# The state update of an attention tile: issued right after the tile's scores and accumulated in the logits' PSUM bank

### What does this kernel compute?

```python
for t in range(S):                                   # linear attention, per batch and head
    cur = einsum('bhd,bhe->bhde', u * k[t], v[t])
    y[t] = einsum('bhd,bhde->bhe', r[t], state + cur)
    state = w * state + einsum('bhd,bhe->bhde', k[t], v[t])
x = y.reshape(3072, 384)
h = x @ w_in                                         # 384 -> 2048
g = where(h >= 1, h, where(h <= -1, 0, (h + 1)**2 / 4))
x = g @ w_out                                        # 2048 -> 384
...                                                  # then top-1 routing by cosine logits over 8 experts,
out = gate * (relu(x @ w1[e]) @ w2[e])               # one expert per token, scaled by its probability
```

### What does the change do?

For the 20 tiles from the fifth on, the update's four matmuls are issued in slot 1, directly after the tile's scores, into the bank `l_ps` in place of `a_ps` bank 0. They no longer wait for `masked`; they wait for the state step of the tile before and, where it applies, for the logits to have left `l_ps`. The output y stays in slot 2 and waits for `masked` as before. VectorE's two state operations stay in slot 3 and read `l_ps`. `make_logits` of a chunk gets a wait for the state step of a tile, and the small turning of the expert embeddings uses columns behind the update's 384 columns of `l_ps`. The first four tiles keep banks and order.

```diff
--- before.py
+++ after.py
@@ -242,6 +242,10 @@
 
         def tile_set(it):
             return first[it] if it < B else set_a
+
+        def state_bank(it):
+
+            return tile_set(it).banks[0] if it < B else l_ps
 
         DIAG_ACT = (0, 1, 2, 4, 5, 6, 7)
         OWN_DVE = (5, 6, 7)
@@ -556,8 +560,8 @@
 
                 def emb_turned():
                     dve.wait_ge(e_turned, 1)
-                    e_link(dve.tensor_copy(en_t[:, :, 0:E], l_ps[:, 0:KD * E].rearrange("p (k e) -> p k e", k=KD)))
-                    e_link(dve.tensor_reduce(n_in_range[:, 0:1], l_ps[0:1, KD * E:KD * E + KD], AX.X, ALU.add))
+                    e_link(dve.tensor_copy(en_t[:, :, 0:E], l_ps[:, HD:HD + KD * E].rearrange("p (k e) -> p k e", k=KD)))
+                    e_link(dve.tensor_reduce(n_in_range[:, 0:1], l_ps[0:1, HD + KD * E:HD + KD * E + KD], AX.X, ALU.add))
                     e_link(dve.tensor_scalar(n_in_range[:, 1:2], n_in_range[:, 0:1], HD - 0.5, None, ALU.is_le))
                     e_link(dve.tensor_copy(wide[:, :], n_in_range[:, 1:2]))
 
@@ -614,10 +618,10 @@
                     if n == 0:
                         dve.wait_ge(stepped, 1)
                         wait(dve, "u_done", it)
-                        raises(dve.tensor_tensor(state[:, b], a.banks[0][:, 0:HD], step, ALU.mult), "stated")
+                        raises(dve.tensor_tensor(state[:, b], state_bank(it)[:, 0:HD], step, ALU.mult), "stated")
                         return
                     wait(dve, "u_done", it)
-                    raises(dve.tensor_tensor(sum_t[:, :], a.banks[0][:, 0:HD], state[:, b], ALU.add), "summed")
+                    raises(dve.tensor_tensor(sum_t[:, :], state_bank(it)[:, 0:HD], state[:, b], ALU.add), "summed")
                     wait(dve, "summed", it - B)
                     wait(dve, "y_done", it)
                     raises(dve.tensor_tensor(state[:, b], sum_t[:, :], step, ALU.mult), "stated")
@@ -776,12 +780,15 @@
                 def update(it):
                     v, a = rkv[:, it % B, 2], tile_set(it)
                     v_here(pe, it)
-                    wait(pe, "masked", it)
                     if it < B:
+                        wait(pe, "masked", it)
                         wait(pe, "k_scaled", it)
+                    else:
+                        wait(pe, "stated", it - 1)
+                        wait(pe, "l_out", it // B - 3 if it % B < 2 else it // B - 2)
                     for pr in range(NPAIR):
                         cols = slice(pr * 2 * D, (pr + 1) * 2 * D)
-                        last = pe.matmul(a.banks[0][:, cols], flat(a.ks[:, 2 * pr:2 * pr + 2]), flat(v)[:, cols],
+                        last = pe.matmul(state_bank(it)[:, cols], flat(a.ks[:, 2 * pr:2 * pr + 2]), flat(v)[:, cols],
                                          start=True, stop=True)
                     raises(last, "u_done")
 
@@ -827,6 +834,8 @@
                         return l_ps[t * GROUP:(t + 1) * GROUP, 0:P]
 
                     wait(pe, "l_out", c - 1)
+                    if c < NC - 2:
+                        wait(pe, "stated", (c + 2) * B + 1)
                     for kk in range(KD):
                         wait(pe, "x_out", c, kk + 1)
                         for t in range(TPC):
@@ -879,8 +888,8 @@
                 def emb_turn():
                     pe.wait_ge(e_step, 2 + NORM_STEPS + 4)
                     for kk in range(KD):
-                        pe.transpose(l_ps[:, kk * E:(kk + 1) * E], e_sb[:, kk * P:(kk + 1) * P], ident[0:E, 0:E])
-                    pe.matmul(l_ps[0:1, KD * E:KD * E + KD], ones[:, 0:1], in_range[:, :], start=True, stop=True).then_inc(e_turned, 1)
+                        pe.transpose(l_ps[:, HD + kk * E:HD + (kk + 1) * E], e_sb[:, kk * P:(kk + 1) * P], ident[0:E, 0:E])
+                    pe.matmul(l_ps[0:1, HD + KD * E:HD + KD * E + KD], ones[:, 0:1], in_range[:, :], start=True, stop=True).then_inc(e_turned, 1)
 
                 for c in range(NC):
                     attn = c < NC - 1
@@ -924,8 +933,8 @@
                                 turn_rk(it)
                             if f % 4 == 1:
                                 scores(it)
+                                update(it)
                             if f % 4 == 2:
-                                update(it)
                                 make_y(it)
                         if c == 0 and f == 13:
                             emb_turn()
```

### What did one profiled run look like?

One profiled execution on the slowest core, in us unless ns is written; L12 is line 12 of the kernel. 1 busy time (PEld: TensorE's weight loads), 2 busy tenths in 40 slices (PEclk: granted clock), 3 DMA queues, 4 the chain that ended last, 5 costly groups with the idle time before them and its releaser, 6 DMA issues. The chain is left out here.

```text
span 797.8 us, 12843 instructions
## 1 busy us (share of the span) xinstructions
PE 736.2 (92%) x4979; PEld 616.6 (77%) x4980; DVE 416.2 (52%) x694; ACT 312.4 (39%) x546; POOL 116.8 (15%) x149
## 2 busy tenths in 40 slices
PE   5789988999999999999999999999359999999995
PEld 4667766788878887788878788888159998999995
DVE  4767775565756564665656563644354322223232
ACT  2465753543454443543454343644333112122120
POOL 7200012022222222012222200000160000000000
PEclk9999999999999999999999999999769999999998
DMA  8891111111121111111110001000350202202021
GB/s 151 217 223 36 31 21 31 50 31 30 30 61 30 30 31 45 45 21 31 30 40 1 2 1 40 1 1 1 120 200 1 80 4 77 80 1 79 0 79 39
DMA packets 88316, 40.36 MB, mean 51 GB/s; under 512 B 77112, under 2 KB 84928, under 8 KB 88256
## 3 DMA queue, kind: packets, MB, share of 16 engines
q1 hardware_dynamic: 86400, 34.61, 17.5%
q10 hardware_dynamic: 1856, 4.93, 1.6%
HBM read 30.10 MB, written 9.44 MB: 50 GB/s over the span
## 5 line engine op out<-in xcount | busy, mean ns | idle before, releaser
L899 PE MATMUL x_ps<-g_p,wout_hi 128*128 128x512 f32 x576 | 187.1, 406 | 10.2 <-DVE wout_lo L654 7.4
L915 PE MATMUL h_ps<-x0T,win_hi 128*128 128x512 f32 x576 | 179.7, 393 | 2.6 <-DVE x0T L629 2.1
L484 ACT ACTIVATE above<-h_ps,minus_one 128x512 f32<-128x512 f32 x96 | 66.0, 688 | 194.4 <-DVE mid L710 193.9
L899 PEld LDWEIGHTS x_ps<-g_p,wout_hi 128*128 128x128 f32 x576 | 104.4, 190 | 39.9 <-issue 13.6
L710 DVE TENSOR_SCALAR mid<-h_ps 128x512 f32<-128x512 f32 x96 | 66.2, 690 | 124.9 <-PE h_ps L915 124.7
L915 PEld LDWEIGHTS h_ps<-x0T,win_hi 128*128 128x128 f32 x576 | 107.4, 189 | 26.0 <-DVE x0T L629 2.4
L1449 PE MATMUL ch_ps<-x_p,w_p 128*128 128x512 f32 x432 | 108.4, 398 | 12.1 <-DVE w_p L1515 12.1
L899 PE MATMUL x_ps<-g_p,wout_lo 128*128 128x512 f32 x288 | 113.5, 394 | 0.0
L915 PE MATMUL h_ps<-x0T,win_lo 128*128 128x512 f32 x288 | 112.6, 391 | 0.0
L714 DVE TENSOR_TENSOR mid<-mid,above 128x512 f32<-128x512 f32 x96 | 72.2, 753 | 73.3 <-ACT mid L485 73.3
L1438 PE MATMUL cy_ps<-w_p,h_p 128*128 128x384 f32 x576 | 107.8, 336 | 0.0
(11 more groups left out here) (212 smaller groups left out, 637.8 us busy)
## 6 DMA issues: line engine op xcount, KB each, us to landing
xr<-xT_scratch SPq DMA_DIRECT2D x8, 768.0 KB, 4.9
rkv<-in_v SPq DMA_DIRECT2D x24, 192.0 KB, 2.9
xT_scratch<-xbuf ACTq DMA_DIRECT2D x6, 768.0 KB, 3.3
out<-acc SPq DMA_DIRECT2D x12, 384.0 KB, 2.5
rkv<-in_r SPq DMA_DIRECT2D x20, 192.0 KB, 2.9
rkv<-in_k SPq DMA_DIRECT2D x20, 192.0 KB, 3.3
win_raw<-in_moe_w_in SPq DMA_DIRECT2D x48, 64.0 KB, 3.1
wout_raw<-in_moe_w_out SPq DMA_DIRECT2D x4, 768.0 KB, 6.9
```

The lines of the kernel that those rows point to most:

```text
L484: raises(act.activation(above[:, f % 2], h_ps[f % 2][:, :], ACT.Relu, bias=minus_one[:, :]), "over")
L899: last = pe.matmul(x_ps[kk][:, :], (wout_hi, wout_lo)[a][:, f, cols], g_p[:, f % NG, b], start=(f == 0 and n == 0), stop=(f == NF1 - 1 and ...
L915: last = pe.matmul(h_ps[f % 2][:, :], (win_hi, win_lo)[a][:, f // QF, kk, cols], x0T[:, c % 2, b, kk], start=(kk == 0 and n == 0), stop=(k ...
```

### What were the times without the change?

| | |
|---|---|
| time, median of 3 | 801.46 us (798.58 to 801.74) |
| the profiled execution, its time / its span | 799.54 us / 797.8 us |
| TensorE matmul (PE) busy | 736.2 us, 92% of the span |
| VectorE (DVE) busy | 416.2 us, 52% |
| ScalarE (ACT) busy | 312.4 us, 39% |
| GpSimd (POOL) busy | 116.8 us, 15% |
| mean granted TensorE clock | 0.975 of full speed |

### Did it help?

New time over old: 0.9918, so faster.

| | before | changed |
|---|---|---|
| time, median of 7 each | 799.42 us | 793.11 us |
| range | 796.87 to 803.34 | 791.96 to 794.93 |
| ratio, 95% interval | | 0.9918 [0.9892, 0.9944] |
| the profiled execution, its time / its span | 799.54 / 797.8 | 794.93 / 793.2 |
| matmul busy | 736.2 us | 736.0 us |

The change made the kernel faster by 6.3 us, 0.8%. The matmul busy time is the same to 0.2 us, so what went was idle time. The last clamp of the fused stage stands at 555 us before and 551 us after, so that stage ends behind 550 us, later than the 500 us named above. In the changed kernel the update is line 791, the scores L776, the output y L812 to L825, the masked copy L611, the large matmuls L924 (`h_ps`) and L908 (`x_ps`).

What follows compares the result with a forecast made beforehand. TensorE was taken to bound the stage, with its own queue plus a few stalls. Short stalls 2.4 us and the long one's 1.04 us make 3.4 us; 0.5 us of clock makes 3.9 off 801.46: 797.6 us, range 794.6 to 801.0.

Steps and rivals of the forecast that it cites:

- four short stalls: TensorE's waits for the masked copy at chunk starts, about 0.6 us each: all should vanish, 4 x 0.6 = 2.4 us.
- the clock: Behind the long stall, y took 1.48 us more at granted clock 0.57; sparing that fall was counted as 0.5 us.
- within 0.5%: Whole kernel: time within 0.5% of before, chance 0.54; faster by over 0.5% had 0.40, slower by over 0.5% 0.06.
- TensorE bounds the stage: Stage where the change acts: TensorE busy for nearly all of it; its own queue plus a few stalls end the time.
- no matmul is saved: The change removes no matmul; it moves the update, about 1.04 us per tile, from slot 2 to slot 1.
- a tile whose masked scores are ready: Most tiles: masked scores are ready when TensorE comes to them, so the move is neutral there.
- the new waits on the logits' bank: Should not bite, since the bank's readers run on VectorE well before the slots that reuse it.
- the long stall: TensorE's 2.86 us wait for the masked copy: shrinks by 1.04 to about 1.8 us, as TensorE reaches y later.
- The stated way to end slower: Logits' bank waits bite, or five clock falls at chunk starts, 1.48 us each, cost 7.4 us: 805.5 us; slower 0.06.

### Why the time fell, and where the prediction went wrong

The main cause is TensorE's idle time at six places (five at waits for the masked copy, one at a wait for the scaled expert embeddings), which the update now fills because it writes another PSUM bank and need not wait until VectorE has copied the masked scores out of the old one. Place by place this is 5.2 us of the 6.3 us measured. With the update put back in its old place, but in the new bank and without that wait, the kernel took 794.66 us against 799.41; with the wait given back too, 798.57 us.

The prediction forecast 3.9 us off a start of 801.46 us, so 797.6 us (794.6 to 801.0). Measured were 793.11 us against 799.42, 6.3 us. Of the nearly 4.5 us between 797.6 and 793.1, 2.0 us lie in the start, a median of three, and 2.4 us in the sum of what the change wins. That sum is the step that failed: four short stalls were 0.8 us too small in it, a wait worth 0.9 us was put at nothing, and the rest is the clock, which gave more than the 0.5 us counted. It gave "within 0.5%" the larger chance (0.54); faster by 0.8% was measured.

Right: that TensorE bounds the stage, that no matmul is saved (busy 736.2 and 736.0 us), that a tile whose masked scores are ready gains nothing by the move unless another wait stands in its new place, and that the new waits on the logits' bank cost nothing (no row of TensorE's waits shows them).

Right in the time and not in the stall: the long stall, at the first tile done inside chunk 0. The prediction let TensorE reach output y an update later, 1.04 us, and the stall shrink by as much, to 1.8 us. The place gave 1.06 us, but the stall only went from 2.86 to 2.44 us. The update also filled a wait of 0.48 us for a part of the first layer's weights, which stood behind the scores and is in no term of the prediction. What fixes the gain is that y starts when the masked copy is done, 7.91 us after the scores before (with an update in between) and 6.79 us after.

Mis-sized: the four short stalls at the chunk starts, put at 4 x 0.6 = 2.4 us, gave 4 x 0.8 = 3.2 us. The 0.6 us was the idle time alone. Scores to output y took 5.06 us before and 4.27 us after, 0.79 us less: 0.60 us idle, and about 0.2 us in the matmuls before and after the wait. With the update in its old place without the wait, the chunk starts gained the same 0.8 us each, so the 0.2 us too hangs on the wait and not on the place. Part of it is seen directly: behind the wait, update start to y start took 149.46 - 148.42 = 1.04 us; in the unbroken stream, update start to the next large matmul takes 145.35 - 144.44 = 0.91 us.

Missing from the sum: TensorE's wait of 1.2 us for the scaled expert embeddings, in slot 13 of chunk 0. The prediction looked only at waits for the masked copy and took the move from slot 2 to slot 1 as neutral elsewhere. But an update issued in slot 13 stands in front of that wait and fills it down to 0.2 us. With that one update moved behind the embeddings, the wait was 1.2 us again and the profiled execution lost 0.94 us there; between executions of equal mean clock the loss was 0.7 to 1.0 us. The wait is not simply worth its length: in the kernel before, with the embeddings turned one slot later, the time stayed at 799.37 us, as TensorE then waited 1.05 us for the masked copy of the same tile.

Mis-sized and misplaced: the clock. The prediction counted 0.5 us for a fall behind the long stall being spared. In one profiled execution of the changed kernel that fall was still there (clock 0.50 at 50 to 53 us), in another there was none, and over all executions the mean granted clock rose from 0.9750 to 0.9772. By the kernel before, 0.75 us for each 0.001, that is 1.6 us. The six filled places sum to 1.06 + 3.2 + 0.94 = 5.2 us. Executions of equal mean clock give 4.4 and 4.5 us directly, and 5.3 us when the clocks that the kernel before never showed are filled in by that slope. So the gain is about 5 us of filled waits and 1 to 1.6 us of clock, with an uncertainty of about 1 us in how it divides.

Why the clock was higher stays open. It is tempting to say that the filled embedding wait spared the fall at 116 us, which followed that wait in the kernel before. No run shows it. Of four profiled executions with the full 1.2 us wait, two had a fall behind it (the kernel before, and the one with update and masked wait back in their old place in the new bank) and two had none (the one with that update moved behind the embeddings, and the one with the updates in their old place without the masked wait). The last two had 6.8 us of half clock at 130 us instead of 3.4. In the first profiled execution of the changed kernel the half clock ahead of 560 us came to 10.2 us, as in the kernel before; there it stood at other times and was not less.

The range failed at its lower end. From the 799.4 us that more executions of the kernel before gave, the same forecast with the same 3 us below it would have reached down to 792.5 us and held the measured 793.11. With that start the result would have been inside, near the lower end, to which the terms that were too small had brought it.

The stated way to end slower, five more falls of the clock at chunk starts, did not happen: from 137 to 560 us, which holds four of the five chunk starts concerned, the granted clock was 1.00 before and after, and the only fall at the first was there before too.

### What carries over to other kernels?

When a change frees some work from a wait, go through every wait of that engine between the work's old and new place, not only the one it is freed from: here one for something unrelated was worth 0.9 us, nearly as much as the largest place. Filling a wait with work from behind it shortens the stream; a wait that is merely removed may turn into the next one behind it, as 1.2 us did here into 1.05 us. For a change of under 1%, look at the mean clock of each execution before reading a median, and do not call a fall of the clock an effect of the change from one profile of each kernel: other variants of the same kernel may show it gone without the supposed cause.

### What did the runs show of the hardware?

TensorE's clock falls to half for single stretches that differ between executions of the same code: with 41 executions of the kernel before, the times lay in three groups, 797.0, 799.2 and 801.6 us, at mean clocks of 0.979, 0.975 and 0.973. The falls seen in the fused stage's profiles lasted 3.4 us or twice that, and one of 3.4 us cost about 1.6 us (-1.06 against -2.62 us of difference to before, in two executions of the changed kernel at the same slot). Where they stand differed from one profiled execution to the next: at 48, 116 and 133 us in the kernel before, at 33, 50 and 132 us in the changed one, nowhere in another execution of it; three variants (updates in the old place without the masked wait; embeddings turned later; one update moved behind the embeddings) had 6.8 us of it at 130 us and none at 116. The Trainium skill, "TensorE: Matmul & The Clock Gate", section "Part 1: The HAM clock gate", says that one kernel measures different counts of slow matmuls at its start from run to run. What the traces here show is the same kind of variation in the middle of a kernel: the same 2.4 us wait was once followed by a fall and once not.
